# Attention and two MLPs on one core: the low part of the finished tokens made on GpSimd instead of VectorE

### What does this kernel compute?

```python
def _attn_ref(q, k, v):                      # 2 batches, 8 heads, 1152 tokens, head_dim 64
    q_pool = q.reshape(B, H, S // 2, 2, D).mean(axis=3)
    scores = np.matmul(q_pool, k.transpose(0, 1, 3, 2)) / np.sqrt(D)
    scores = scores - np.max(scores, axis=-1, keepdims=True)
    attn = np.exp(scores)
    attn = attn / (np.sum(attn, axis=-1, keepdims=True) + 1e-09)
    return np.matmul(attn, v)

x = attn_out.transpose(0, 2, 1, 3).reshape(B * S, H * D)       # 1152 tokens x 512
h = x @ w_in                                                   # 512 x 2048
y = (np.maximum(h, 0.0) + np.log1p(np.exp(-np.abs(h)))) @ w_out
rms = np.sqrt(np.mean(y * y, axis=-1, keepdims=True) + 1e-06)
xn = y / rms * rms_g
g = xn @ w_gate                                                # 512 x 1536
out = (g / (1.0 + np.exp(-g)) * (xn @ w_val)) @ w_out2
```

### Which lines change?

The low parts of the outputs of pairs 0, 1 and 2 are subtracted by GpSimd. Its loop over four pairs becomes two pairs written out and a loop over pairs 2 and 3, each turn of which begins with the low parts of the output of pair i - 2 and then splits pair i; the low parts for pair 2 follow the loop. VectorE keeps only the low parts of the last pair, for which ScalarE signals the new semaphore x_end instead of x_hi_ok.

```diff
-SLOT_X = {3: 0, 5: 1}
@@ GpSimd
-            loop = looper(pool, [*heads, whi_ok, f_ready])
+            loop = looper(pool, [*heads, x_hi_ok, whi_ok, f_ready])
...
+            def x_lo(f, part):
+                pool.wait_ge(x_hi_ok.sem, x_hi_ok.more())
+                cols = part_cols(part)
+                g.tensor_tensor(xblock(xt_lo, f)[:, cols], o_t[:, cols], xblock(xt_hi, f)[:, cols].bitcast(F32),
+                                ALU.subtract).then_inc(x_done.sem, 1)
...
             with loop(0, B):
-                with loop(0, H // 2, heads):
+                split_pair()
+                split_pair()
+                with loop(2, H // 2, [*heads, x_hi_ok]) as i:
+                    for part in range(2):
+                        x_lo(i - 2, part)
                     split_pair()
+                for part in range(2):
+                    x_lo(H // 2 - 2, part)
                 for s in range(WR):
                     weight_lo(s)
@@ ScalarE
-            def x_hi(f, part):
+            def x_hi(f, part, end=False):
                 act.wait_ge(x_raw.sem, x_raw.more())
-                a.copy(xblock(xt_hi, f)[:, part_cols(part)], o_t[:, part_cols(part)]).then_inc(x_hi_ok.sem, 1)
+                done = x_end if end else x_hi_ok
+                a.copy(xblock(xt_hi, f)[:, part_cols(part)], o_t[:, part_cols(part)]).then_inc(done.sem, 1)
...
                 for part in range(2):
-                    x_hi(NF - 1, part)
+                    x_hi(NF - 1, part, end=True)
@@ VectorE
             def x_lo(f, part):
-                dve.wait_ge(x_hi_ok.sem, x_hi_ok.more())
+                dve.wait_ge(x_end.sem, x_end.more())
...
                     maximum(k, ps_s1 if k == 1 and prev is None else ps_s)
-                    if k in SLOT_X and prev is not None:
-                        x_lo(prev, SLOT_X[k])
```

More of the change, by code:

```diff
@@ L203, in attention_mlp_program @@
         inv_raw, inv_ok, inv_full = ch("inv_raw"), ch("inv_ok"), ch("inv_full")
-        x_raw, x_hi_ok, x_done = ch("x_raw"), ch("x_hi_ok"), ch("x_done")
+        x_raw, x_hi_ok, x_end, x_done = ch("x_raw"), ch("x_hi_ok"), ch("x_end"), ch("x_done")
         wraw_in = [ch(f"wraw_in{s}") for s in range(WR)]
@@ L518, in _ @@
             d = nc.vector
-            loop = looper(dve, [s_full, t_hi, side_ok, inv_full, x_hi_ok, e_ready, l_ready, r_ready, g_hi,
+            loop = looper(dve, [s_full, t_hi, side_ok, inv_full, x_end, e_ready, l_ready, r_ready, g_hi,
                                 y_ready, sq_ready, rms_ok, gate_full, val_full, silu_ok, z_hi, o_full,
@@ L601, in _ @@
                 head_pair()
-                with loop(1, H // 2, [s_full, t_hi, side_ok, inv_full, x_hi_ok, dve_self]) as i:
+                with loop(1, H // 2, [s_full, t_hi, side_ok, inv_full, dve_self]) as i:
                     head_pair(i - 1)
```

### What did one profiled run look like?

One profiled execution on the slowest core, in us unless ns is written; L12 is line 12 of the kernel. 1 busy time (PEld: TensorE's weight loads), 2 busy tenths in 40 slices (PEclk: granted clock), 3 DMA queues, 4 the chain that ended last, 5 costly groups with the idle time before them and its releaser, 6 DMA issues.

```text
span 750.8 us, 14968 instructions
## 1 busy us (share of the span) xinstructions
PE 703.0 (94%) x5068; PEld 681.3 (91%) x5068; DVE 478.1 (64%) x665; ACT 410.6 (55%) x681; POOL 412.3 (55%) x404
## 2 busy tenths in 40 slices
PE   6989999998779999999989999999888799999998
PEld 6889899987779999999979899989778799999997
DVE  2989999679981165551069999894999412755401
ACT  2977788566753253333149787874767324433420
POOL 5787774067674434444587776622777544444441
PEclk9999999999999999999999999999999899999999
DMA  8326321021223313323826516020212222222221
GB/s 217 93 67 158 94 63 56 1 57 57 65 62 85 98 57 98 84 84 86 228 71 154 122 36 157 0 56 16 70 56 71 74 82 78 75 84 84 85 71 64
DMA packets 28484, 62.18 MB, mean 83 GB/s; under 512 B 3744, under 2 KB 3872, under 8 KB 28448
## 3 DMA queue, kind: packets, MB, share of 16 engines
q1 hardware_dynamic: 27008, 59.26, 28.8%
q10 hardware_dynamic: 1440, 2.43, 0.9%
HBM read 59.31 MB, written 2.36 MB: 82 GB/s over the span
## 4 chain that ended last, share of the span: by engine, by line
PE 47%; PEld 20%; DVE 16%; issue 8%; POOL 4%; ACT 2%; DMA 1%; SPq 0%; DVEq 0%; PEldq 0%; POOLq 0%; ACTq 0%
PE ps L744 8%; PE ps L806 8%; PE ps L803 8%; PE ps L804 8%; PEld ps L803 7%; PEld ps L806 7%; PE ps L731 7%; DVE prob L634 7%; PEld ps L804 6%; PE ps L721 5%; PE ps L722 4%; DVE prob L527 2%; DVE prob L627 2%; DVE prob L625 2%; DMA k_raw<-in_kT 1%
## 5 line engine op out<-in xcount | busy, mean ns | idle before, releaser
L324 POOL TENSOR_TENSOR w_lo<-w_raw,w_hi 128x512 fp32r<-128x512 f32 x136 | 192.5, 1416 | 227.3 <-ACT w_hi L360 218.4
L803 PE MATMUL ps<-xt_hi,w_hi 128*128 128x288 f32 x640 | 180.3, 297 | 16.6 <-DVEq L632 16.6
L804 PE MATMUL ps<-xt_lo,w_hi 128*128 128x288 f32 x640 | 178.4, 294 | 0.0
L803 PEld LDWEIGHTS ps<-xt_hi,w_hi 128*128 128x128 f32 x640 | 120.2, 188 | 20.9 <-issue 20.7
L803 PE MATMUL ps<-big_hi,w_hi 128*128 128x288 f32 x448 | 127.7, 299 | 10.9 <-DVE big_lo L620 6.8
L806 PE MATMUL ps<-xt_hi,w_lo 128*128 128x288 f32 x640 | 136.8, 295 | 0.0
L804 PE MATMUL ps<-big_lo,w_hi 128*128 128x288 f32 x448 | 126.9, 299 | 0.0
L360 ACT CAST w_hi<-w_raw 128x512 fp32r<-128x512 f32 x136 | 83.3, 614 | 75.2 <-PE ps L806 73.7
L804 PEld LDWEIGHTS ps<-xt_lo,w_hi 128*128 128x128 f32 x640 | 120.3, 188 | 0.1
L527 DVE TENSOR_SCALAR_CACHE_REDUCE prob<-ps 128x1152 f32<-128x1152 f32 x72 | 97.6, 1355 | 35.6 <-PE ps L722 32.8
L371 ACT ACTIVATE prob<-prob,neg_max 128x1152 f32<-128x1152 f32 x72 | 91.0, 1263 | 32.4 <-DVE prob L527 32.4
(11 more groups left out here) (69 smaller groups left out, 1092.2 us busy)
## 6 DMA issues: line engine op xcount, KB each, us to landing
w_raw<-in_w_stream SPq DMA_DIRECT2D x136, 256.0 KB, 2.6
k_raw<-in_kT SPq DMA_DIRECT2D x32, 288.0 KB, 4.6
q_raw<-in_qT SPq DMA_DIRECT2D x32, 288.0 KB, 5.9
v_raw<-in_v SPq DMA_DIRECT2D x16, 288.0 KB, 7.6
out_x<-prob ACTq DMA_DIRECT2D x8, 288.0 KB, 2.3
ident<-in_eye ACTq DMA_DIRECT2D x1, 64.0 KB, 1.8
gain<-in_rms_g ACTq DMA_DIRECT2D x1, 2.0 KB, 1.8
```

What stands on the lines that cost most here:

```text
L324: g.tensor_tensor(w_lo[:, s, :], w_raw[:, s, :], w_hi[:, s, :].bitcast(F32), ALU.subtract).then_inc(pool_self.sem, 1)
L803: mm(dst[:, half], wh, x_h[:, half], start=start, stop=False)
L804: mm(dst[:, half], wh, x_l[:, half], start=False, stop=False)
```

### How fast was the old version?

| | |
|---|---|
| median of 3 runs | 752.67 us (751.49 to 753.16) |
| profiled execution, own time | 752.63 us |
| its span | 750.8 us |
| PE busy | 703.0 us, 94% |
| VectorE (DVE) busy | 478.1 us, 64% |
| ScalarE (ACT) busy | 410.6 us, 55% |
| GpSimd (POOL) busy | 412.3 us, 55% |
| granted TensorE clock | 0.988 |

### What did the forecast say?

TensorE's order of work was taken to decide the attention's time, VectorE nearly gapless beside it. 752.7 + 9.4 (new wait) - 2.4 (VectorE's relief) = about 759.7 us; range 755.0 to 764.0 us.

### What happened to the run time?

Run time went up by 1.1%.

| | before | after |
|---|---|---|
| median | 752.08 us (750.87 to 753.16) | 760.11 us (759.51 to 761.13) |
| ratio, 95% interval | | 1.0109 (1.0088 to 1.0129): slower |
| profiled execution, own time | 752.63 us | 759.96 us |
| its span | 750.8 us | 758.2 us |

What follows compares the result with a forecast made beforehand.

Steps and rivals of the forecast that it cites:

- The wait: Slot 4: TensorE's values' matmuls wait for GpSimd's part 0; 2.3, 1.4, 1.0 us stay in pairs 1 to 3, 9.4 us in all.
- a smaller wait behind it: TensorE's wait for the fold behind the slot 4 matmuls, 0.29 us shown, some 0.4 us with weight load, gives back part.
- The unrolled pairs: GpSimd in pair 1: the split of v, ending at 59.86 us, perhaps ends 1.5 us earlier with the pair unrolled.
- The loop's turn: GpSimd in pair 2: between the end of v's split and part 0's subtraction, the turn takes 1.48 us.
- VectorE's relief: Attention, six pairs: two subtractions per pair leave VectorE, credited 0.3 to 0.5 us per pair, about 2.4 us in all.
- the part of 256 columns: VectorE's subtraction before a stretch in which it waits for TensorE's scores anyhow; counted as nothing.
- The later split of the keys: GpSimd splits keys some 4 to 5 us later; should still be ready before the next pair's scores and cost nothing.

### Why was the prediction right?

The main cause of the 8.0 us (ratio 1.0109) is one wait. TensorE may not write the next output before the first part of the finished tokens (256 columns) has its low part. On GpSimd that subtraction stands behind the split of v and the loop's turn, and TensorE waited for it 10.2 us in six waits, where it had not waited before. With that first part alone put back on VectorE the kernel took 749.15 us, faster than the 752.1 us of the kernel before; with the second part (320 columns) alone put back it took 761.31 us. The forecast named this wait and its place. A pair of heads goes through slots 0 to 8 with one maximum on VectorE in each; the delays below are by how much these maxima start later in the trace of the kernel after.

- *The wait, 9.4 us over two batches after what a smaller wait behind it gives back.* Right: the six steps from slot 4 to slot 5 sum to 9.31 us. For pairs 1, 2 and 3 the forecast had 2.3, 1.4 and 1.0 us in either batch; measured were 3.83, 1.21, 0.96 us in the first and 1.09, 1.28, 0.94 us in the second. That the sum fits so closely is luck: pair 1 of the first batch was 1.5 us longer, pair 1 of the second 1.2 us shorter.
- *The unrolled pairs might bring GpSimd 1.5 us forward in pair 1.* Wrong, and this is the 1.5 us of the first batch. GpSimd waits for the load of k behind either form, 3.11 us before and 3.16 us after; its split of v ended at 59.80 us against 59.86 us. The unrolling alone gave 752.22 us, no difference. In the second batch GpSimd waits for v to come free before that split, as in the later pairs, so TensorE has no such lead over it, and the wait is as long as there.
- *The loop's turn is a term of its own, 1.48 us.* Right: 1.47 us in pair 2. With the same subtractions put in front of the turn TensorE waited 4.7 us instead of 10.2 us and the kernel took 752.17 us. The wait gave 5.6 us of these 8 us; most of the rest were the small additions of the last point.
- *VectorE's relief, 0.3 to 0.5 us a pair, 2.4 us.* The size was right: five pairs gave 0.41 to 0.61 us each, 2.6 us, and the part of 256 columns gave nothing, as said. With no such subtraction on any engine the same steps sum to 2.8 us over six pairs. The relief varies because the subtraction of 320 columns took 0.49 to 0.95 us in the kernel before, by what GpSimd did beside it; the forecast had read one of the six, 0.76 us. In pair 1 of the first batch the granted clock fell to 0.50 for some 3 us after the long wait, and that step lost 0.75 us instead. So the net of the six was 1.88 us.
- *The later split of the keys costs nothing.* Right as far as the runs tell: in the changed kernel no delay grows by more than 0.01 us from one pair of a batch to the next. With the keys 3.55 us late but the wait gone the kernel took 749.15 us.
- *Not in the sum: additions of 4 or 5 columns on VectorE that wait out GpSimd's two-operand instructions.* The change shifted GpSimd's work, and other additions were hit: +1.3 us on balance in the attention, in one trace of each kernel.

Added up: 9.31 - 1.88 + 1.32 = 8.75 us by the steps listed, against 8.0 us of delay at the end of the second attention; the difference lies in small steps at other slots and between the batches. Some 0.6 us of that delay was made up in what follows, so the span grew by 7.4 us in the profiled executions. The medians differ by 8.0 us, where the forecast had 7.0 us.

### What carries over to other kernels?

When an operation is moved to an engine with more idle time, its place in that engine's order can decide more than the load: ask what stands in front of it when its input is ready (here a split that waits for something else, and a loop's turn of 1.2 to 1.5 us) and who waits for its output. The same twelve subtractions on GpSimd gave 760.1, 752.2 or 748.5 us by place alone. Before counting on an idle engine, look for its gap in the timeline of that slot: in five of six pairs GpSimd had one of some 1.7 us or more just before the split of v, and there the first part cost TensorE nothing. And count as relief only what stands in the way: the twelve subtractions took 7.4 us of VectorE's time, and 2.8 us of it reached the end of the attention.

### What did the runs show of the hardware that was not expected?

- A VectorE addition of 4 columns, 0.16 us alone, took up to 1.88 us where it met a two-operand instruction of GpSimd, and ended with it; nearly all of that reached the end where it stood in the chain (steps of 1.03 to 1.22 us). A reciprocal of the same 4 columns ran in 0.17 us in the middle of a GpSimd instruction of 2.70 us. Dropping the additions (1e-9 on sums of exponentials with a largest term of 1) took the kernel before from 751.7 to 748.31 us. The Trainium skill, "SBUF — State Buffer", section "SBUF: two separate sides", names the forms that share GpSimd's ports; that an instruction of 4 columns pays the full price is what these rows add.
- VectorE's subtraction of 320 columns, 0.49 us alone, took 0.75 to 0.95 us beside GpSimd's two-operand instructions in the kernel before, and 2.37 us once in the run that only wrote out two turns of GpSimd's loop. There it started at 427.88 us inside a GpSimd instruction of 427.24 to 429.91 us and ended at 430.25 us.
- A time that one engine gains can be lost at the next wait for an engine with its own pace. From the changed kernel the same dropping gave only 0.8 us between the medians: TensorE's wait in pair 1 of the first batch grew from 3.49 to 5.07 us, and the two pairs 1 took back 3.6 us of what the additions gave.
- After a wait of 3.49 us the granted clock of TensorE was 0.50 for some 3 us (nine transposes in 2.12 instead of 1.14 us). It fell to 0.50 behind waits of 5.07, 2.62 and 1.66 us for the same low part in other runs too; behind those of 1.2 to 1.57 us it stayed at 1.00.
